# Folding q's scale into the maximum, inverting the row sums after the turn, and placing the first gate rows from on-chip memory

**Trace summary.** The page is one execution under the profiler, slowest core; times in us unless marked ns, Lnnn a source line. Parts: engine busy times, 40 slices in busy tenths (PEclk is TensorE's granted clock), DMA queues, the critical chain, the costliest instruction groups (busy, mean ns, idle before and its releaser), DMA issues. The chain is left out here.

```text
span 537.8 us, 10219 instructions
## 1 busy us (share of the span) xinstructions
PE 490.7 (91%) x3312; PEld 451.7 (84%) x3312; DVE 394.5 (73%) x886; ACT 332.4 (62%) x844; POOL 258.9 (48%) x246
## 2 busy tenths in 40 slices
PE   1596997857999999898999999998999999999997
PEld 0485876647988999898988999898989999998997
DVE  7496798999768985888667967898568857745340
ACT  4778775664877765766777755776677557433322
POOL 5358453454578834644666636533668363104000
PEclk9999898887999999999999999999999999999999
DMA  6746356333434322344333332343343120200002
GB/s 190 238 131 158 97 135 180 95 90 99 125 90 115 77 62 62 89 134 136 90 89 90 90 87 69 86 114 106 87 119 92 47 68 14 99 1 1 0 1 89
DMA packets 46886, 50.32 MB, mean 94 GB/s; under 512 B 24881, under 2 KB 29137, under 8 KB 46834
## 3 DMA queue, kind: packets, MB, share of 16 engines
q1 hardware_dynamic: 46834, 49.68, 34.5%
HBM read 25.83 MB, written 4.95 MB: 57 GB/s over the span
## 5 line engine op out<-in xcount | busy, mean ns | idle before, releaser
L698 ACT ACTIVATE prob<-prob,neg_max 128x128 f32<-128x128 f32 (+4 forms) x160 | 95.8, 601 | 75.3 <-DVE neg_max L830 74.6
L830 DVE CUSTOM_DVE_ANT_0 prob<-score,mask_b 128x128 f32<-128x128 f32 (+4 forms) x159 | 81.5, 536 | 41.8 <-PE score L966 21.8
L612 POOL TENSOR_TENSOR q<-raw,raw_hi 64x576 fp32r<-64x576 f32 x32 | 48.0, 1501 | 102.3 <-issue 91.7
L848 DVE TENSOR_TENSOR pt_lo<-turned,pt_hi 128x128 fp32r<-128x128 f32 (+4 forms) x160 | 72.9, 484 | 29.3 <-ACT pt_hi L707 29.0
L976 PE MATMUL turned<-ident,prob 128*128 128x128 f32 (+1 forms) x480 | 66.3, 270 | 23.4 <-DVE pt_lo L848 23.3
L976 PEld LDWEIGHTS turned<-ident,prob 128*128 128x128 f32 (+1 forms) x480 | 52.7, 146 | 39.1 <-issue 27.1
L707 ACT ACTIVATE pt_hi<-turned 128x128 fp32r<-128x128 f32 (+4 forms) x160 | 62.4, 431 | 34.1 <-PE turned L976 33.5
L876 DVE SCALAR_TENSOR_TENSOR u_t<-x_t,taps,u_t 128x576 f32<-128x576 f32 x64 | 77.7, 1214 | 1.8
L985 PE MATMUL attn_o<-pt_hi,v_hl 128*128 128x256 f32 (+2 forms) x224 | 62.9, 300 | 0.9 <-DVE x_t L856 0.9
L958 PE MATMUL score<-k,q 68*128 68x256 f32 (+2 forms) x128 | 47.5, 380 | 13.9 <-DMA k<-cum_dram 12.0
L985 PE MATMUL attn_o<-pt_lo,v_hl 128*128 128x256 f32 (+2 forms) x224 | 59.1, 299 | 0.0
(11 more groups left out here) (141 smaller groups left out, 982.9 us busy)
## 6 DMA issues: line engine op xcount, KB each, us to landing
q<-raw_hi SPq DMA_DIRECT2D x64, 144.0 KB
k<-raw_hi SPq DMA_DIRECT2D x64, 144.0 KB
raw<-in_q SPq DMA_DIRECT2D x32, 144.0 KB, 2.7
raw<-in_k SPq DMA_DIRECT2D x32, 144.0 KB, 2.9
r_bc<-r_dram SPq DMA_DIRECT2D x32, 144.0 KB, 3.2
out<-work SPq DMA_DIRECT2D x32, 144.0 KB, 1.9
v_raw<-in_v SPq DMA_DIRECT2D x32, 128.0 KB, 2.7
u_t<-in_moe_w_in SPq DMA_DIRECT2D x7, 256.0 KB, 4.6
```

The source lines that it names most:

```text
L612: pool.tensor_tensor(q2[p][0:D, :], raw[0:D, :], raw_hi[0:D, :].bitcast(F32), ALU.subtract).then_inc(lo_made, 1)
L698: act.activation(prob_view(i), prob_view(i), ACT.Exp, bias=neg_max[p][0:rows[i], i:i + 1], scale=-1.0, accum_out=row_sum[p][0:rows[i], i:i ...
L830: dve.tensor_tensor_reduce(prob_view(i), score_view(g, i), mask_b[0:rows[i], at:at + width[i]], -1.0, -LEAST, ALU.add, ALU.min, neg_max[g ...
L848: dve.tensor_tensor(pt_view(pt_lo, i), turned_view((g + i) % 2, i), pt_view(pt_hi, i).bitcast(F32), ALU.subtract).then_inc(pt_lo_done, 1)
```

**Old kernel.**

| what | value |
|---|---|
| median of 3 runs | 537.31 us (535.88 to 538.78) |
| the profiled execution: its own time / its span | 539.67 us / 537.8 us |
| TensorE busy | 490.7 us (91%) |
| VectorE busy | 394.5 us (73%) |
| ScalarE busy | 332.4 us (62%) |
| GpSimd busy | 258.9 us (48%) |

**Task.**

```python
scores = (q @ k^T) / 8
cum = cumsum(maximum(s, 0))                       # one gate value per token
bias = minimum(-(cum[i] - cum[j]), 0)
scores = where(j > i, -1e9, scores + bias)
attn = exp(scores - rowmax(scores))
attn = attn / (rowsum(attn) + 1e-9)
x = attn @ v                                      # heads side by side: 512 channels
# block 1: sigmoid of a 5-tap causal convolution of x, times x @ w_val, times w_out
# block 2: relu(x @ w_in) -> u, v; v normed over its channels, mixed over tokens
#          by w_spatial, + b_spatial; out = (u * v) @ w_out2
```

**Patch.** The scaling of q by 0.125 on VectorE is gone. q and k go to the product unscaled, the gate's sums are multiplied by 8 where they are clipped at zero, the mask value becomes -8e9, and the operation that takes the maximum multiplies by -0.125 where it had multiplied by -1. All factors are powers of two.

The row sums are turned by TensorE first; VectorE adds the 1e-9 and inverts them in the turned 5x128 tile. The copy on ScalarE is gone, the store waits for the inversion, and VectorE's call has another place in the order.

For head 0 the gate rows go from the tiles where they were made straight to the operands, in four DMA copies of one row each, where two copies had read them back from memory. ScalarE splits q and k of head 0 ahead of the gate's sums, the store of the sums for later heads goes behind head 0's placing, and the load of the taps goes behind that of q and k.

```diff
-MASKED = -1.0e9
+MASKED = -8.0e9
...
-         'invert_sums': 4.35,
+         'invert_sums': 5.9,
-         'scale_q': -5.2,
-         'first_scale_q': -4.15,
...
-         'keep_sums': 5.3,
...
             opening("first_weights")
+            opening("split_qk", 0)
             opening("cumulate")
-            opening("scale_q", 0)
+            opening("place_qk", 0)
             opening("keep_cumulated")
-            opening("split_qk", 0)
-            opening("place_qk", 0)
             opening("load_qk", 1)
...
             def setup():
                 sp.dma_start(work[0][0:NH, :], ...).then_inc(s_loaded, 16)
-                sp.dma_start(taps[:], ...).then_inc(const_loaded, 16)
...
             def first_weights():
+                sp.dma_start(taps[:], ...).then_inc(const_loaded, 16)
...
                 if g == 0:
-                    place_cumulated(g, p)
+                    place_first()
+
+            def place_first():
+                for n, t in enumerate((k2, q2)):
+                    sp.wait_ge(cum_split, n + 1)
+                    row = words(t[1][0:1, :])
+                    sp.dma_start(words(q1[0][D + 2 + n:D + 3 + n, :]), row).then_inc(copied[0], 16)
+                    sp.dma_start(words(k1[0][D + n:D + 1 + n, :]), row).then_inc(copied[0], 16)
...
             def store_sums(g):
-                sp.wait_ge(r_copied, g + 1)
+                sp.wait_ge(inv_done, g + 1)
...
             def split_qk(g):                       # ScalarE
-                act.wait_ge(q_scaled, g + 1)
+                act.wait_ge(qk_loaded, 32 * (g + 1))
...
             def exp(g, i):
                 if i == 0:
-                    wait(act, inv_done, g - 1)
+                    wait(act, r_turned, g - 1)
...
-            def keep_sums(g):
-                act.wait_ge(r_turned, g + 1)
-                wait(act, r_stored, 16 * g)
-                act.activation(r_t, attn_o[0:NT, 0:P], ACT.Copy).then_inc(r_copied, 1)
...
             def cumulate():
-                dve.tensor_scalar(work[0][0:NH, :], work[0][0:NH, :], 0.0, None, ALU.max)
+                dve.tensor_scalar(work[0][0:NH, :], work[0][0:NH, :], 0.0, 1.0 / SCALE, ALU.max, ALU.mult)
...
-                dve.tensor_tensor_reduce(prob_view(i), score_view(g, i), mask_b[...], -1.0, -LEAST,
+                dve.tensor_tensor_reduce(prob_view(i), score_view(g, i), mask_b[...], -SCALE, -LEAST,
                                          ALU.add, ALU.min, neg_max[...])
-            def scale_q(g):
-                dve.wait_ge(qk_loaded, 32 * (g + 1))
-                dve.tensor_scalar(raw[0:D, :], raw[0:D, :], SCALE, None, ALU.mult).then_inc(q_scaled, 1)
             def invert_sums(g):
-                dve.wait_ge(exp_done, NT * (g + 1))
-                wait(dve, r_stored, 16 * (g - 1))
-                dve.tensor_scalar(row_inv[p][:, :], row_sum[p][:, :], SUM_EPS, None, ALU.add)
-                dve.reciprocal(row_inv[p][:, :], row_inv[p][:, :]).then_inc(inv_done, 1)
+                dve.wait_ge(r_turned, g + 1)
+                wait(dve, r_stored, 16 * g)
+                dve.tensor_scalar(r_t, attn_o[0:NT, 0:P], SUM_EPS, None, ALU.add).then_inc(r_copied, 1)
+                dve.wait_ge(r_copied, g + 1)
+                dve.reciprocal(r_t, r_t).then_inc(inv_done, 1)
...
             def turn_sums(g):                      # TensorE
-                pe.wait_ge(inv_done, g + 1)
-                pe.transpose(attn_o[0:NT, 0:P], row_inv[g % 2][:, :], ident[:, :]).then_inc(r_turned, 1)
+                pe.wait_ge(exp_done, NT * (g + 1))
+                pe.transpose(attn_o[0:NT, 0:P], row_sum[g % 2][:, :], ident[:, :]).then_inc(r_turned, 1)
```

More of the change, by code:

```diff
@@ L107 @@
 PV_CALLS = ("pv_first", "turn_sums", "pv_second", "pv_rest")
-HEAD_CALLS = PV_CALLS + ("keep_sums", "copy_low", "combine", "divide", "invert_sums", "store_sums", "spread_sums",
-                         "load_qk", "scale_q", "split_qk", "place_qk", "load_v", "split_v")
-OPENING = {"load_qk": 1, "scale_q": 0, "split_qk": 0, "place_qk": 0, "load_v": 0}
+HEAD_CALLS = PV_CALLS + ("copy_low", "combine", "divide", "invert_sums", "store_sums", "spread_sums",
+                         "load_qk", "split_qk", "place_qk", "load_v", "split_v")
+OPENING = {"load_qk": 1, "split_qk": 0, "place_qk": 0, "load_v": 0}
 def build(nc, q, k, v, s, w_val, conv_w, w_out_t, w_in, w_spatial, b_spatial, w_out2, out_t):
@@ L188, in build @@
         row_sum = [sb(f"row_sum_{p}", [P, NT], F32) for p in range(2)]
-        row_inv = [sb(f"row_inv_{p}", [P, NT], F32) for p in range(2)]
         r_bc = sb("r_bc", [P, S], F32)
@@ L213, in build @@
         v_loaded = sem("v_loaded")
-        q_scaled = sem("q_scaled")
         raw_hi_done = sem("raw_hi_done")
@@ L222, in build @@
         exp_done = sem("exp_done")
-        sum_guarded = sem("sum_guarded")
         inv_done = sem("inv_done")
@@ L505, in setup @@
                 sp.dma_start(work[0][0:NH, :], s.rearrange("b h s -> (b h) s")).then_inc(s_loaded, 16)
-                sp.dma_start(taps[:], conv_w.rearrange("(c p) k -> p c k", p=P)).then_inc(const_loaded, 16)
             def keep_cumulated():
@@ L513, in first_weights @@
             def first_weights():
+                sp.dma_start(taps[:], conv_w.rearrange("(c p) k -> p c k", p=P)).then_inc(const_loaded, 16)
                 for n in range(FIRST_LOADS):
@@ L606, in split_qk @@
                 p = g % 2
-                pool.wait_ge(q_scaled, g + 1)
                 pool.wait_ge(raw_hi_done, g + 1)
@@ L680, in split_qk @@
             def split_qk(g):
-                act.wait_ge(q_scaled, g + 1)
+                act.wait_ge(qk_loaded, 32 * (g + 1))
                 if g > 0:
-                    act.wait_ge(copied[1 - g % 2], 96 * ((g + 1) // 2))
+                    act.wait_ge(copied[1 - g % 2], 96 * ((g + 1) // 2) + 32 * (g % 2))
                     act.wait_ge(lo_made, 2 * g)
@@ L774, in _ @@
             run(ORDER["act"], {"cumulate": cumulate, "bias_rows": bias_rows, "weights_hi": weights_hi, "split_qk": split_qk, "split_v": split_v,
-                 "exp": exp, "turn": turn, "keep_sums": keep_sums, "copy_low": copy_low, "x_hi": x_hi, "tanh": tanh, "evict": evict, "split": split,
+                 "exp": exp, "turn": turn, "copy_low": copy_low, "x_hi": x_hi, "tanh": tanh, "evict": evict, "split": split,
                  "comb_evict": comb_evict})
@@ L791, in cumulate @@
                 dve.wait_ge(s_loaded, 16)
-                dve.tensor_scalar(work[0][0:NH, :], work[0][0:NH, :], 0.0, None, ALU.max).then_inc(scan_step, 1)
+                dve.tensor_scalar(work[0][0:NH, :], work[0][0:NH, :], 0.0, 1.0 / SCALE, ALU.max, ALU.mult).then_inc(scan_step, 1)
                 dve.wait_ge(scan_step, 1)
@@ L829, in scores @@
                 at = FULL * P + P - width[i] if i < FULL else 0
-                dve.tensor_tensor_reduce(prob_view(i), score_view(g, i), mask_b[0:rows[i], at:at + width[i]], -1.0, -LEAST,
+                dve.tensor_tensor_reduce(prob_view(i), score_view(g, i), mask_b[0:rows[i], at:at + width[i]], -SCALE, -LEAST,
                                          ALU.add, ALU.min, neg_max[g % 2][0:rows[i], i:i + 1]).then_inc(max_done, 1)
-            def scale_q(g):
-                dve.wait_ge(qk_loaded, 32 * (g + 1))
-                dve.tensor_scalar(raw[0:D, :], raw[0:D, :], SCALE, None, ALU.mult).then_inc(q_scaled, 1)
             def invert_sums(g):
-                p = g % 2
-                dve.wait_ge(exp_done, NT * (g + 1))
-                wait(dve, r_stored, 16 * (g - 1))
-                dve.tensor_scalar(row_inv[p][:, :], row_sum[p][:, :], SUM_EPS, None, ALU.add).then_inc(sum_guarded, 1)
-                dve.wait_ge(sum_guarded, g + 1)
-                dve.reciprocal(row_inv[p][:, :], row_inv[p][:, :]).then_inc(inv_done, 1)
+                dve.wait_ge(r_turned, g + 1)
[3 more added lines that the diff above has]
+                dve.reciprocal(r_t, r_t).then_inc(inv_done, 1)
             def turn(g, i):
@@ L916, in _ @@
             run(ORDER["dve"], {"setup": setup, "cumulate": cumulate, "keep_cumulated": keep_cumulated, "later_setup": later_setup,
-                 "weights_lo": weights_lo, "bias_rows": bias_rows, "scores": scores, "scale_q": scale_q, "invert_sums": invert_sums, "turn": turn,
+                 "weights_lo": weights_lo, "bias_rows": bias_rows, "scores": scores, "invert_sums": invert_sums, "turn": turn,
                  "combine": combine, "x_lo": x_lo, "tap": tap, "comb_evict": comb_evict, "evict": evict, "split": split,
@@ L946, in scores @@
                 if i == 0:
-                    pe.wait_ge(copied[p], 96 * (g // 2 + 1))
+                    pe.wait_ge(copied[p], 96 * (g // 2 + 1) + 32 * (1 - p))
                     pe.wait_ge(lo_made, 2 * (g + 1))
```

**Outcome.** New time over old: 1.0225, so slower.

The changed kernel took 550.38 us (median of 4 runs, 548.31 to 557.57) against 537.89 us (535.88 to 538.78) for the kernel before: a ratio of 1.0225, with a 95% interval of 1.0171 to 1.0278. It is slower by about 12 us. The run of 557.57 us is a slow one, with a lower granted clock, and the ratio leaves it out. The profiled execution took 548.31 us, with a span of 546.5 us; the two profiled executions lie 8.6 us apart, so the traces show that much of the 12 us.

The account below looks back on a forecast made before the run. VectorE and TensorE were taken to share the limit until about 160 us, TensorE alone later. About 3.5 us early, perhaps 1 us later and 0 for the opening were totalled as 4.3 us: 533.0 us, range 528.5 to 537.3.

Parts of the forecast that it names:

- About 0.7 us of VectorE a head goes.: On VectorE, the q scaling (513 ns) goes and the guard falls from 413 to an estimated 200 ns a head.
- VectorE's work is worth time in the first 160 us or so, and little later.: Ten heads before 160 us return about 3.5 us; the remaining 22, with TensorE 98% busy, perhaps 1 us.
- The store starts later, but the division is not on the path of TensorE.: After the inversion, the sums are stored later, but the division needing them does not delay TensorE; no cost counted.
- The first product moves by between 1 us earlier and nothing: In the opening, the split starts about half a microsecond earlier but four row copies follow; counted as 0.
- The danger named beside it: In the opening, four row copies with long issue time push the next head's, value and weight loads back 0.8 us.
- Total 4.3 us faster.: Whole kernel: the gains before and after 160 us, with 0 for the opening, give 533.0 us.
- the forecast's steady half microsecond a head: In the first 160 us, about ten heads each free 0.5 to 0.7 us of VectorE time, 5 to 7 us.
- The other side: Row copies delay loads 0.8 us, later inversion holds up store and DMA queue: 540 us; slower by over 0.5%: 0.09.

Follow-up runs that it names:

- The multiplication on 5x128: The changed kernel with the reciprocal on the 5x128 tile replaced by a multiplication by 1.0 on the same tile: 550.46 us against 539.38, ratio 1.0194.

**Why the prediction was wrong.**

The forecast was 4.3 us faster, 533.0 us; the changed kernel is some 12 us slower, 550.38 us.

The main cause. The reciprocal of the turned sums takes 944 ns on a 5x128 tile; the one it replaced took 191 ns on 128x5. With the reciprocal left out of the changed kernel, the ratio to the kernel before fell from 1.0225 to 1.0021, some 11 us. The kernel before has a reciprocal too, so that the new shape alone is worth some 9 of these 11 us, an estimate in proportion to the busy time. The second part is the place of the inversion in VectorE's order, behind the convolution taps: moved from 5.9 to 5.5, ahead of the last low part of the probabilities, the next head's maxima and the taps, the changed kernel fell to 1.0099, some 7 us. Both together, without the reciprocal and with the place at 5.5, gave 0.9884. With the old inversion put back and all the rest of the change kept, the ratio was 0.9917. What the place costs at which point is open: at one gate product (the operation of VectorE that frees the PSUM of a block's product for TensorE) it can be followed in the trace, but in the pair of runs without the reciprocal the earlier place shortened TensorE's waits for the low parts (24.6 to 18.6 us) and lengthened those for the gate products (5.0 to 8.2 us).

Point by point:

- "About 0.7 us of VectorE a head goes." This is the step that failed. The removed scaling was sized rightly (530 ns over all heads), and the guard (the added 1e-9) that reads PSUM takes 282 ns against the 200 estimated. But the sum had no term for the reciprocal at all: it was taken over as if its time did not hang on the tile's shape. It grew by 753 ns. The balance a head is -530 - 408 - 191 + 282 + 944 = +97 ns where -700 was counted. Both tiles hold 640 numbers, so the time goes by the elements in a partition and not by the size of the tile: a line through the two shapes, the only ones measured, has (944 - 191) / (128 - 5) = 6.1 ns an element. The Trainium skill, "VectorE: DVE Perf Modes", section "Walkthrough: the 8-slice pipeline in each mode", says that the reciprocal is an iterative division with a repeat count of 8. The trace agrees in so far as the slope is some six times that of another operation of VectorE here: the low parts take 488 ns for 320 elements in a partition and 682 ns for 512, 1.0 ns an element. The count itself no run shows.

- "VectorE's work is worth time in the first 160 us or so, and little later." Wrong in its second half. From 160 to 460 us VectorE is busy 74 to 84% of the time in the kernel before, and yet 1.3 us at one point of its order became a longer pause of TensorE: before the gate product of batch 3 the pause grew from 1.39 to 3.61 us, in a stage where TensorE was 98% busy. The shares of busy time did not show it. The waits did: in the kernel before, TensorE already waited three times for this product, 5.9 us in all, and 23.3 us for the low parts; in the changed kernel it waits 9.2 and 28.4. In the changed kernel, the turn of the sums is 4.5 us ahead of the kernel before at head 8 (115 us) and 8.7 us behind it at head 31, so the loss lies behind the first 115 us.

- "The store starts later, but the division is not on the path of TensorE." Not so in the trace. ScalarE takes its calls in order, and splits the divided tile ahead of the next head's exponentials, so that a late division holds up the softmax and the taps behind it. Between heads 23 and 25 the store ran 0.5 us later relative to TensorE, and division, split and taps came later with it. Its own share of the 7 us for the place was not measured apart from that of the order.

- "The first product moves by between 1 us earlier and nothing", counted as 0. Within that span in the profile, 11.81 us against 11.96; but in four of the five other profiles with the new opening it started at 12.47 to 12.92 us, so no gain is shown. The danger named beside it, that four copies of 0.6 us of issue each push the next loads back, came true with 1.14 us. Head 0's sums are turned 1.3 us later, but they are 1.1 us late with the old opening and the new inversion too, so how much of it is the opening is open. The lag is made up for within three heads.

- "Total 4.3 us faster." Without the new inversion the gain is real: with the old inversion put back the kernel is 4.5 us faster, with an interval of 2.9 to 6.0 us. That is what scaling and opening give together; the two were not run apart. Even the split is near the forecast (3.5 us in the first 160 us and 1 us behind): the turn of the sums is 4.7 us ahead at head 8 and 5.6 at head 31. That is partly luck, for it came in another way than the forecast's steady half microsecond a head. Of the lead, 3.9 us arise between heads 2 and 3, where the kernel before has a pause of TensorE of 3.85 us and the low clock behind it, and the kernel with the old inversion a pause of 1.42 us and the full clock. Much of the removed scaling became idle time of VectorE: ahead of one of a head's low parts it waits for ScalarE, 19.6 us in all 32 heads of the kernel before and 28.8 us in the kernel with the old inversion, which takes 9 of the 17 us.

- The other side was named with 540 us, by the opening and the held-up store. The direction was there, but neither the reciprocal nor the gate product was in it.

**What to carry to other kernels.**

The reciprocal costs by the elements in a partition, not by the size of the tile: turning a 128x5 tile into 5x128 makes 5 columns into 128, and 191 ns into 944. It should be done in the tall shape, before the turn. When a call changes its shape, every instruction in it needs a duration of its own in the sum. When a call moves in an engine's fixed order, look at what stands directly behind its new place and who waits for that. Waits of a busy engine that are already in the trace can grow, whatever the busy share of the engine that it waits for.

**What the runs showed of the hardware.**

The clock of TensorE doubled the price of one pause. After the pause of 3.61 us the granted clock stood at 0.50, the lower of its two levels (1.2 of 2.4 GHz), while it stayed at 1.00 after the pause of 1.39 us in the kernel before. The same stretch in windows (start:end, length, busy PE, PEld, DVE, ACT, POOL, clock, DMA share, GB/s), after and then before:

```profile
368.50:372.00 3.50, 3.23 (x13) 3.21 (x14) 1.78 (x6) 1.68 (x4) 0.00 (x0) 0.50 0.55 172
372.00:377.00 5.00, 5.00 (x34) 5.00 (x33) 2.37 (x8) 2.67 (x9) 0.80 (x1) 0.78 0.48 124
```

```profile
365.60:369.00 3.40, 3.34 (x26) 3.34 (x27) 1.82 (x7) 1.80 (x4) 0.00 (x0) 1.00 0.68 209
369.00:374.00 5.00, 5.00 (x39) 4.62 (x38) 4.93 (x14) 3.79 (x12) 1.59 (x2) 1.00 0.00 0
```

Twelve products took 3.25 us instead of 1.85. The gate product came 3.10 us late and the turn of head 25's sums 5.61: the 2.5 us between them were lost while the clock was low. The same stands behind the gain between heads 2 and 3: from 52 to 57 us the kernel before, after its pause of 3.85 us, and then the changed kernel with the old inversion, after a pause of 1.42 us:

```profile
52.00:57.00 5.00, 4.43 (x16) 4.05 (x17) 3.75 (x10) 2.87 (x8) 4.84 (x4) 0.50 0.51 119
```

```profile
52.00:57.00 5.00, 4.36 (x30) 4.04 (x31) 5.00 (x13) 4.49 (x12) 4.92 (x4) 1.00 0.50 117
```

The length of a pause alone does not tell which level follows: in the changed kernel the clock was 1.00 in the 3 us after a pause of 2.05 us at 99 us.

A small operation from SBUF to SBUF on VectorE can take several times its length beside GpSimd. The multiplication on 5x128 took 217 ns at least and 1428 at most. All 19 instances of over 300 ns began while GpSimd was at work in the trace, and so did 9 of the 13 short ones. The guard on 128x5 of the kernel before, with a mean of 408 ns and a median of 171, did the same: its 9 long instances all began within a GpSimd instruction, and only 5 of its 23 short ones. One of them (start us, us):

```profile
206.75 1.42 POOL L633 TENSOR_TENSOR x_t<-x_t,r_bc 128x576 f32<-128x576 f32 x1 [2.69 <-DMA r_bc<-r_dram]
207.04 1.16 DVE L842 TENSOR_SCALAR row_inv<-row_sum 128x5 f32<-128x5 f32 x1
```

In the changed kernel the guard that reads PSUM took 282 ns and the reciprocal 944 (944 to 946), with no long instances, though 26 and 28 of their 32 instances began within a GpSimd instruction. The Trainium skill, "GPSIMD Engine Reference", section "Specifications", lists GpSimd's access to SBUF as shared with VectorE, with contention for instructions in a two-port mode or with two SBUF inputs. The traces agree in that the guard on 128x5, which has one input tile in SBUF, is held up; whether it runs in a two-port mode they do not show. They show no such delay for the reciprocal.
